# The second MLP's input projection as Strassen's seven half-size products

### Which function is being tuned?

```python
x = attn_out.transpose(0, 2, 1, 3).reshape(1536, 320)
x1 = ((x @ w_a) * (x @ w_b)) @ w_out          # 320 -> 1536 -> 320
h = x1 @ w_in                                  # 320 -> 2048
out = np.maximum(0.01 * h, h) @ w_out2         # 2048 -> 320
```

### Which lines change?

Tiles of the second MLP go in pairs: 256 hidden features x 512 tokens, seen as 2 x 2 blocks of 128 features x 256 tokens. Seven products of block sums (the Winograd form), each of 4 matmuls of 256 columns, take the place of 16 matmuls of 512 columns. The first MLP's output is kept unsplit in SBUF (x1), brought by DMA into operand blocks with the last 64 features as two blocks of 32, summed on GpSimd, and split into parts on ScalarE, VectorE and GpSimd for the first four weight pairs and two token groups, on GpSimd alone for the rest. ScalarE copies products 1 and 5 to SBUF, VectorE adds up the four blocks in five steps. Products 2 and 3 accumulate onto 1 and 5 in their banks, 7 and 4 onto 6. The output matmuls of the two tiles before are set between the products in pieces of 128 tokens; three output banks move.

```diff
+NPAIR = NT2 // 2
...
+A11, A12, S3, A22, S1, S2, S4 = range(NM)
+B11, T1, B21, B22, T3, T2, T4 = range(NM)
+PRODUCTS = {1: (A11, B11), 2: (A12, B21), 3: (S4, B22), 4: (A22, T4), 5: (S1, T1), 6: (S2, T2), 7: (S3, T3)}
+REST = 32
+AW, BW = NM * P, NM * CT
+PAIRW = 3 * AW + 4 * DM
+OPSW = 3 * BW
+PAIR0_AT = NT1 * W1C + AB
+SHARED_AT = {36: ("w", 0), 37: ("x", 0), 39: ("x", 1), 41: ("w", 1), 43: ("w", 2), 45: ("w", 3)}
+SHARED = 4
+MADE = [*SHARED_AT.values(), *(("w", p) for p in range(SHARED, NPAIR)), ("x", N2 - 1)]
...
+        OUT = (5, 2, 3, 4)
+        M1_BANK, M5_BANK, M6_BANK = 0, 6, (7, 1)
...
+                if p == 0:
                     sp.wait_ge(xs_ready, x0_parts(NCH))
                     sp.wait_ge(x0_ready, 2 * NCH)
                 else:
-                    sp.wait_ge(p2_done, TILES1 - NT1 + j - EXTRA + 1)
-                if j >= NT1:
-                    sp.wait_ge(w_ready, NT1 + j - NT1 + 1)
-                sp.dma_start(w2_raw(j), w2_d[j]).then_inc(raw_in[j % NT1], 16)
+                    sp.wait_ge(p2_done, TILES1 - NT1 + min((p * PAIRW - 1) // W1C + 1, NT1))
+                sp.dma_start(pair_f[p][:, 0:2 * AW].rearrange("p (k n) -> p k n", k=2)[:, :, 0:4 * P],
+                             w2_d[p, :, 0:8 * P].rearrange("p (k n) -> p k n", k=2)).then_inc(w2_in[p], 16)
+                sp.dma_start(w2_out(p, 1, 0, True, 2), w2_d[p, :, 8 * P:]).then_inc(w2_in[p], 16)
+            def load_ops(g):
+                groups = [n for n, (c, chunks) in enumerate(SPANS1) if c < 2 * (g + 1)]
+                sp.wait_ge(x1_copied, x1_copies(groups[-1] + 1))
+                sp.wait_ge(rest_added, groups[-1] + 1)
+                if g >= 2:
+                    sp.wait_ge(m_done[4], NPAIR * (g - 1))
+                cols = slice(2 * g * CT, 2 * (g + 1) * CT)
+                sp.dma_start(operand(ops_f[g % 2], CT, 1, B11, 4).rearrange("p (k t) -> p k t", k=2),
+                             x1[:, 0:2, cols]).then_inc(ops_in[g], 16)
+                for q in range(P // REST):
+                    for k, n in enumerate((B11, B21)):
+                        sp.dma_start(operand(ops_f[g % 2], CT, 0, n, 2)[REST * q:REST * (q + 1)],
+                                     x1[REST * k:REST * (k + 1), 2, cols]).then_inc(ops_in[g], 16)
...
+            def sums(what):
+                kind, n = what
+                if kind == "w":
+                    pool.wait_ge(w2_in[n], 2 * 16)
+                    buf, size = pair_f[n], P
+                    terms = ((S1, S3, A22, ALU.add), (S3, A11, S3, ALU.subtract), (S2, S1, A11, ALU.subtract),
+                             (S4, A12, S2, ALU.subtract))
+                else:
+                    pool.wait_ge(ops_in[n], 9 * 16)
+                    buf, size = ops_f[n % 2], CT
+                    terms = ((T3, B22, T1, ALU.subtract), (T1, T1, B11, ALU.subtract), (T2, B22, T1, ALU.subtract),
+                             (T4, B21, T2, ALU.subtract))
+                both = buf[:, 0:2 * NM * size].rearrange("p (k n) -> p k n", k=2)
+                for k, (out, x, y, op) in enumerate(terms):
+                    if k:
+                        pool.wait_ge(summed, 4 * MADE.index(what) + k)
+                    a, b, c = (both[:, :, i * size:(i + 1) * size] for i in (out, x, y))
+                    nc.gpsimd.tensor_tensor(a, b, c, op).then_inc(summed, 1)
+            def finish(what):
+                high, low, _, _, whole = parts(what)
+                pool.wait_ge(rest_split, MADE.index(what) + 1)
+                nc.gpsimd.tensor_scalar(high, whole, 1.0, 1.0, ALU.mult, ALU.mult).then_inc(full_rounded, 1)
+                pool.wait_ge(full_rounded, MADE.index(what) + 1)
+                nc.gpsimd.tensor_tensor(low, whole, high.bitcast(F32), ALU.subtract).then_inc(full_split, 1)
...
-            for j in range(NT2):
-                w2_split(j)
+            sums(("w", 0))
+            sums(("x", 0))
+            finish(("w", 0))
+            sums(("x", 1))
+            finish(("x", 0))
+            sums(("w", 1))
+            finish(("x", 1))
+            sums(("w", 2))
+            finish(("w", 1))
+            sums(("w", 3))
+            finish(("w", 2))
+            finish(("w", 3))
+            for p in range(SHARED, NPAIR):
+                prepare(("w", p))
+                prepare_out(p)
+            prepare(("x", 2))
...
+            def round_rest(what):
+                _, _, mixed, rest, _ = parts(what)
+                act.wait_ge(summed, 4 * MADE.index(what) + 4)
+                act.activation(mixed, rest, ACT.Identity).then_inc(rest_rounded, 1)
+                kind, p = what
+                if kind == "w":
+                    act.activation(w2_out(p, 0, 0, False, 2), w2_out(p, 1, 0, True, 2),
+                                   ACT.Identity).then_inc(out_rounded, 1)
+            def copy_m1(n):
+                act.wait_ge(m_done[1], n + 1)
+                if n:
+                    act.wait_ge(c21_done, n)
+                act.activation(m1_copy[:], banks[:, M1_BANK, 0:CT], ACT.Identity).then_inc(m1_copied, 1)
...
+            def copy_hidden(k):
+                if k % 2:
+                    act.wait_ge(c22_done, k // 2 + 1)
+                else:
+                    act.wait_ge(c12_done, k // 2 + 1)
+                if k:
+                    act.wait_ge(gate2_done, k)
+                else:
+                    act.wait_ge(gate_done, TILES1)
+                act.activation(acp[:], banks[:, h_bank(k), :], ACT.Identity).then_inc(copy2_done, 1)
+            def hidden_high2(k):
+                act.wait_ge(gate2_done, k + 1)
+                act.wait_ge(p2_done, outputs_before(k))
+                act.activation(hh[:, k % 3], banks[:, h_bank(k), :], ACT.Identity).then_inc(high2_done, 1)
+            def copy_x1(t):
+                for n, (kc, out) in enumerate(out_banks(t)):
                     act.wait_ge(ot_ready, 2 * t.g + kc.stop)
-                    act.activation(xs[:, kc, t.cols], out, ACT.Identity).then_inc(xh1_done, 1)
+                    act.activation(x1[:, kc, t.cols], out, ACT.Identity).then_inc(x1_copied, 1)
                 act.wait_ge(p2_done, t.n + 1)
                 if t.g:
...
-            for t in [Tile(n) for n in range(TILES)]:
+            for t in [Tile(n) for n in range(TILES1)]:
                 copy_product(t)
                 if t.n + 3 < NT1:
                     w1_high(t.n + 3)
                 hidden_high(t)
-                if t.layer == 0:
-                    attention(2 * t.n)
-                if t.n >= LAG:
-                    behind_output(Tile(t.n - LAG))
-                if t.layer == 0:
-                    attention(2 * t.n + 1)
+                if t.n in SHARED_AT:
+                    round_rest(SHARED_AT[t.n])
+                attention(2 * t.n)
+                if t.n >= LAG and Tile(t.n - LAG).last:
+                    copy_x1(Tile(t.n - LAG))
+                attention(2 * t.n + 1)
+            for n in range(N2 * NPAIR):
+                copy_m1(n)
+                if n:
+                    copy_hidden(2 * n - 1)
+                copy_m5(n)
+                if n == 1:
+                    copy_x1(Tile(TILES1 - 1))
+                elif n > 1 and n % NPAIR == 1:
+                    copy_outputs(n // NPAIR - 1)
+                if n:
+                    hidden_high2(2 * n - 1)
+                copy_hidden(2 * n)
+                hidden_high2(2 * n)
+            copy_hidden(2 * N2 * NPAIR - 1)
+            hidden_high2(2 * N2 * NPAIR - 1)
             copy_outputs(N2 - 1)
...
+            def first_sum(n):
+                dve.wait_ge(m1_copied, n + 1)
+                dve.wait_ge(m_done[6], n + 1)
+                if n:
+                    dve.wait_ge(c12_done, n)
+                nc.vector.tensor_tensor(m16[:], banks[:, M6_BANK[n % 2], 0:CT], m1_copy[:], ALU.add).then_inc(m16_done, 1)
+            def sum_c12(n):
+                dve.wait_ge(m16_done, n + 1)
+                dve.wait_ge(m_done[2], n + 1)
+                dve.wait_ge(m_done[3], n + 1)
+                nc.vector.tensor_tensor(banks[:, M1_BANK, CT:TG], banks[:, M5_BANK, 0:CT], m16[:],
+                                        ALU.add).then_inc(c12_done, 1)
+            def second_sum(n):
+                dve.wait_ge(c12_done, n + 1)
+                dve.wait_ge(m_done[7], n + 1)
+                nc.vector.tensor_tensor(banks[:, M5_BANK, 0:CT], banks[:, M6_BANK[n % 2], 0:CT], m1_copy[:],
+                                        ALU.add).then_inc(m167_done, 1)
+            def sum_c21(n):
+                dve.wait_ge(m_done[4], n + 1)
+                c21 = banks[:, M6_BANK[n % 2], 0:CT]
+                nc.vector.tensor_tensor(c21, c21, m1_copy[:], ALU.add).then_inc(c21_done, 1)
+            def sum_c22(n):
+                dve.wait_ge(m167_done, n + 1)
+                dve.wait_ge(m5_copied, n + 1)
+                nc.vector.tensor_tensor(banks[:, M6_BANK[n % 2], CT:TG], banks[:, M5_BANK, 0:CT], m5_copy[:],
```

(195 more changed lines are left out.)

140 lines of the change are left out of this document (80 added, 60 removed).

### Where does the old version spend its time?

The page is one execution under the profiler, slowest core; times in us unless marked ns, Lnnn a source line. Parts: engine busy times, 40 slices in busy tenths (PEclk is TensorE's granted clock), DMA queues, the critical chain, the costliest instruction groups (busy, mean ns, idle before and its releaser), DMA issues.

```text
span 433.8 us, 7404 instructions
## 1 busy us (share of the span) xinstructions
PE 426.6 (98%) x2943; PEld 376.9 (87%) x2943; DVE 197.7 (46%) x353; ACT 172.6 (40%) x353; POOL 105.9 (24%) x87
## 2 busy tenths in 40 slices
PE   7899999999999999999999999999999999999997
PEld 6699999999888878888888888999999999999996
DVE  5643757666274446425222226333343333433333
ACT  5677574643552632224222225333333333333332
POOL 1897933140140120069444420000000000000000
PEclk9999999999999999999999999999999999999999
DMA  6989226262070210060111110000010000010001
GB/s 182 379 330 370 109 89 239 72 258 71 0 256 3 70 63 2 1 233 2 66 68 66 66 35 0 2 0 2 0 63 0 2 0 2 20 42 0 2 1 60
DMA packets 11396, 34.97 MB, mean 81 GB/s; under 512 B 1354, under 2 KB 3338, under 8 KB 10082
## 3 DMA queue, kind: packets, MB, share of 16 engines
q1 hardware_dynamic: 10750, 33.34, 21.4%
q10 hardware_dynamic: 612, 1.16, 0.9%
HBM read 32.41 MB, written 2.05 MB: 79 GB/s over the span
## 4 chain that ended last, share of the span: by engine, by line
PE 92%; DMA 4%; ACT 1%; DVE 1%; issue 1%; SPq 0%; ACTq 0%; DVEq 0%
PE banks L1069 49%; PE banks L1107 19%; PE banks L1093 15%; PE banks L934 3%; PE banks L971 2%; DMA w_raw<-w 2%; DMA qk_buf<-qk 2%; PE banks L960 1%; PE banks L980 1%; DMA a_scratch<-a_cum 1%; PE banks L990 1%; PE banks L946 1%; ACT weights L551 0%; ACT y_transposed L569 0%; ACT hidden_high L643 0%
## 5 line engine op out<-in xcount | busy, mean ns | idle before, releaser
L1069 PE MATMUL banks<-x_parts,w_slots 128*128 128x512 f32 (+1 forms) x984 | 196.0, 350 | 0.4 <-ACT a_copy L636 0.3
L1069 PEld LDWEIGHTS banks<-x_parts,w_slots 128*128 128x128 f32 x984 | 158.7, 189 | 23.1 <-issue 0.8
L636 ACT ACTIVATE a_copy<-banks 128x512 f32<-128x512 f32 (+1 forms) x96 | 52.2, 543 | 132.4 <-PE banks L1069 132.2
L643 ACT ACTIVATE hidden_high<-banks 128x512 fp32r<-128x512 f32 (+1 forms) x96 | 52.3, 545 | 101.3 <-DVE banks L848 64.4
L857 DVE TENSOR_TENSOR hidden_low<-banks,hidden_high 128x512 fp32r<-128x512 f32 (+1 forms) x96 | 60.0, 625 | 62.3 <-ACT hidden_high L643 60.0
L848 DVE TENSOR_TENSOR banks<-banks,a_copy 128x256 f32<-128x256 f32 (+1 forms) x48 | 27.0, 563 | 85.4 <-PE banks L1069 78.0
L850 DVE SCALAR_TENSOR_TENSOR banks<-banks,a_copy 128x512 f32<-128x512 f32 x48 | 33.6, 699 | 69.8 <-ACT a_copy L636 69.8
L1093 PE MATMUL banks<-hidden_high,w_slots 128*128 128x256 f32 (+1 forms) x240 | 64.7, 343 | 0.0
L1107 PE MATMUL banks<-w_slots,hidden_high 128*128 128x320 f32 x216 | 47.8, 308 | 0.0
L1093 PE MATMUL banks<-hidden_low,w_slots 128*128 128x256 f32 (+1 forms) x144 | 47.4, 336 | 0.0
L1093 PEld LDWEIGHTS banks<-hidden_high,w_slots 128*128 128x128 f32 x240 | 41.3, 190 | 5.3 <-issue 0.6
(11 more groups left out here) (109 smaller groups left out, 336.0 us busy)
## 6 DMA issues: line engine op xcount, KB each, us to landing
w_raw<-w SPq DMA_DIRECT2D x12, 576.0 KB, 6.4
qk_buf<-qk SPq DMA_DIRECT2D x5, 1024.0 KB, 9.2
weights<-a_scratch SPq DMA_DIRECT2D x5, 1024.0 KB, 7.8
w_raw<-w SPq DMA_DIRECT2D x9, 352.0 KB, 2.7
w_raw_extra<-w SPq DMA_DIRECT2D x7, 352.0 KB, 5.6
tok_buf<-tok SPq DMA_DIRECT2D x6, 320.0 KB, 4.7
tok_buf<-tok SPq DMA_DIRECT2D x5, 336.0 KB, 3.1
o_gate<-og SPq DMA_DIRECT2D x5, 320.0 KB, 2.8
```

What stands on the lines that cost most here:

```text
L636: act.activation(acp[:, 0:t.size], banks[:, t.bank if t.layer else 0, 0:t.size], ACT.Identity).then_inc(copy_done, 1)
L643: act.activation(hh[:, t.n % 3, 0:t.size], banks[:, t.bank, 0:t.size], ACT.Identity).then_inc(high_done, 1)
L1069: ins = nc.tensor.matmul(banks[:, bank, 0:t.size], w, xs[:, xi, t.cols], start=(n == 0), stop=(n == len(terms) - 1))
```

### How long did it take before?

| what | value |
|---|---|
| profiled execution: time, span | 435.54 us, 433.8 us |
| TensorE busy | 426.6 us (98%), 2943 matmuls |
| VectorE, ScalarE, GpSimd busy | 197.7, 172.6, 105.9 us |
| granted TensorE clock | 1.0 of full in every slice |
| chain of waits, TensorE's share | 92% |
| first matmul of the second MLP starts | 254.7 us |
| ReLU gate, 128x512 on VectorE (L850), one | 699 ns |
| copy of the product, 128x512 on ScalarE (L636), 290 to 400 us, one | 599 ns |
| first MLP, 128x256 matmuls, start to start (99.73, 99.85, 99.97 us) | 0.12 us |
| GpSimd, 128x704: rounding, subtraction | 784 ns, 1712 ns |

### Faster or slower?

New time over old: 1.033, so slower.

The kernel after takes 449.8 us (median of 4 runs, 448.3 to 450.2) against 435.15 us before: ratio 1.033, 95% interval 1.0305 to 1.0356, 14.7 us slower. The profiled execution took 448.31 us, its span is 446.6 us.

What follows compares the result with a forecast made beforehand. TensorE was taken to set the time in the second MLP. From 435.1 us, about 6 us gained over 24 pairs and 5 us lost to exposed work gave 433.8 us, range 430.0 to 438.5.

Steps and rivals of the forecast that it cites:

- The failed step: Operand preparation on GpSimd: claimed to end ahead of each pair's turn in the second MLP, so no cost was counted.
- The gain in columns: Second MLP's input projection: 28 matmuls cost 3.36 to 3.50 us against 3.68 us a pair; 24 pairs gain about 6 us.
- The steady wait on VectorE's low part: Second MLP, steady pair: the previous tile's low part is ready just when its output pieces come up; loss under 0.1 us.
- The price at the edges: Second MLP's second pair, two group turns and end: work becomes exposed there, costing 5 us in all.
- the late addition of the first MLP's last rows: Second MLP's second pair: VectorE adds the first MLP's last output rows late and holds a bank, about 1.7 us.
- the copies at two group turns: Second MLP's two group turns: copies of the outputs hold the first piece, about 0.8 us each.
- the last tile's chain: End of the kernel: sum, copy, gate, high and low outlast the work left for TensorE, about 1.7 us.
- The other side: VectorE's in-order chain, second MLP: stalling 0.25 us a pair eats the gain, ending at 439 to 440 us; slower 0.3.

### Why was the prediction wrong?

**The main cause of the measured outcome.** The change makes the kernel 14.7 us slower because its operand preparation stops TensorE in the last group of the first MLP; the second MLP itself adds 1.0 us. The second MLP's first product starts at 266.5 us instead of 254.7 us. There are two causes. VectorE's subtractions in the preparation have two inputs in SBUF and do not run while a GpSimd instruction that started before them runs (5.84 us for one that takes 2.02 us with GpSimd still); taking one input from PSUM, with the order unchanged (and 1536 of 1792 columns in two of the steps), brought the kernel from 449.8 to 440.8 us. And ScalarE waits in program order for sums that GpSimd has not made (7.06 us), in front of the product copy that frees TensorE's bank; doing that rounding two tiles later (and that of one weight pair one tile later) brought 4.8 us. With both the kernel took 436.03 us, 1.0028 of before. In the profiled run of the changed kernel TensorE was idle for 1.77, 3.58 and 3.73 us there, and the lowered clock behind the last two cost 3.1 us more; the clock is part of both causes. The kernels with a PSUM input leave the true low parts out, so they tell what the collision costs and are no finished remedy.

**The failed step** is the one that put the preparation at nothing, because GpSimd ends with the operands ahead of each pair's turn. That deadline was indeed met: in the changed kernel no product waits for its operands, GpSimd ends with the weights at 309.5 us and then idles 22.4 us. But only the deadline in the second MLP was reckoned. That ScalarE and VectorE take part in the preparation while they serve the first MLP, in order, and that VectorE's share has a form that excludes GpSimd, had no term in the sum; the missing term measured 13.8 us (449.8 against 436.03 us). The Trainium skill, page "SBUF — State Buffer", section "Who interferes with whom", says that a VectorE instruction with two SBUF inputs contends with a GpSimd instruction that reads SBUF, and that the shared port pair is an exclusive lock. The runs agree: 64 columns took 4.04 us beside a GpSimd instruction of 4.00 us, and with an input in PSUM the durations fell to their own. When the two meet, and what stands behind, the rule does not say; that the traces had to show.

**The gain in columns: right, in a part undersized.** Predicted was that 28 matmuls of 256 columns cost 3.36 to 3.50 us against 3.68 us for the sixteen of 512, a gain near 0.25 us a pair. They cost 3.36 us, the low end, so 0.32 us. The steady wait on VectorE's low part was put under 0.1 us and is about 0.14 us. A pair of tiles fell from 7.18 to 7.02 us, so 24 pairs gained 3.8 us where 6 us were forecast.

**The price at the edges: right in kind.** Named were the late addition of the first MLP's last rows (about 1.7 us), the copies at two group turns (0.8 us each), and the last tile's chain (1.7 us), 5 us. Measured waits: 1.25 us behind that addition, 0.42 us at each turn as idle time (the pair there takes 7.66 instead of 7.02 us, so 0.64 us), 1.09 us at the end, and 0.65 us at the start of the second pair that had not been named: 4.3 us. From the first product to the last pair's end both kernels take the same, (431.7 + 7.02) - 266.5 = 172.2 us against 48 x 3.59 = 172.3 us, and the rest is the longer tail. The prediction had 6 us against 5 us, a gain of 1 us; the waits and pair times above give 3.8 against 4.3 us, and the trace as a whole a loss of 1.0 us in the second MLP (180.1 against 179.1 us; 0.5 us of it is not assigned to a wait). So even without the preparation's stalls the change does not gain: with them gone the kernel took 436.03 us, inside the range that was given, 430.0 to 438.5 us, but slower than before.

**The other side.** The way to a slower time that was named, a stall of 0.25 us a pair on VectorE's chain, 439 to 440 us, is not what happened. The measured wait on that chain is 0.14 us a pair. VectorE was suspected, in the wrong stage, and ScalarE was not.

### What carries over to other kernels?

When work is handed to engines that also serve the running stage, reckon its price in the stage where it runs: each in-order engine must find its inputs ready when it comes to the step, and what stands behind the step waits too. In these runs a VectorE instruction with two SBUF inputs beside a busy GpSimd cost what was left of the GpSimd instruction on top of its own time, however short it was itself (4.04 us for 64 columns). An input from PSUM avoided that. Making GpSimd stand aside freed the one instruction (2.02 us) but not the kernel (450.4 us), because the work that GpSimd then did later met the next subtraction. An eighth fewer columns in shorter matmuls gave 0.32 of 3.68 us a pair here (9%); the steady wait left 0.16 us of it, and the waits at the edges took that back.

### What did the runs show of the hardware?

- VectorE with two SBUF inputs against GpSimd: 5.84 us (1792 columns on 32 partitions), 4.56 us (640 columns on 128), 4.04 us (64 columns on 32), against 2.02, 0.82 and at most 0.47 us without the collision. It works the other way too: GpSimd's four sums of 256 columns took 4.91 us in the same place, and 3.19 us undisturbed. VectorE steps that read one input from PSUM kept their times beside GpSimd.
- TensorE's clock: after idle times of 3.58 and 3.73 us the next eight matmuls took 3.66 and 3.42 us instead of 2.0 us; the granted clock between 216 and 232 us was 0.79. After idle times of 2.6 and 1.3 us, in the profiled execution of the run with the later and short subtraction, it stayed at 1.0. But after one of 2.67 us, in that of the run with a PSUM input and the order unchanged, the next 16 matmuls took 6.76 us instead of 3.79 us (granted clock 0.66 between 216 and 226 us). With only the rounding placed later, the eight matmuls after an idle time of 3.07 us took 2.12 us, so at full clock, and the eight after the next one, 2.60 us, took 3.17 us (0.64 between 249 and 253 us). So the length of the last pause alone does not tell whether the clock falls.
- Two matmuls of 256 columns cost 0.24 us, one of 512 columns 0.23 us: halving the columns costs 4% here.
